# Value products over five steps in the second attention stage, and a new order of POOL's cuts and of the mixing stage's helpers

### What does this kernel compute?

```python
# 1: attention with a cumulative bias
scores = scale * np.matmul(q, k.transpose(0, 1, 3, 2))
cum = np.cumsum(np.maximum(s, 0.0), axis=-1)
bias = -(cum[:, :, :, None] - cum[:, :, None, :])
scores = np.where(causal, -1e9, scores + np.minimum(bias, 0.0))
attn = np.exp(scores - np.max(scores, axis=-1, keepdims=True))
attn = attn / (np.sum(attn, axis=-1, keepdims=True) + 1e-09)
x = merge_heads(np.matmul(attn, v))
# 2: low-rank token mixing (rank 32), then two layers (512 -> 2048 -> 512)
u = x + (x.transpose(0, 2, 1) @ U @ V).transpose(0, 2, 1)
x = u + np.maximum(u @ w_ch1, 0.0) @ w_ch2
# 3: four attention experts, the two best of each token by gate, weighted
for e in range(4):
    a = causal_softmax(scale * (x @ wq[e]) @ (x @ wk[e]).T)
    out += gate(x, e) * ((a @ (x @ wv[e])) @ wo[e])
```

### What does the change do?

In the second attention stage the last key tile's value products stand at step 2 of the group instead of step 1, and the low part is folded at step 3 instead of step 2; the first attention stage keeps both. POOL's cut of a pair takes queries and keys in one copy and one subtraction, except at the very first pair, where keys still go first. In the mixing the first weight piece is split at (0, 4) instead of (1, 2), the second at (3, 3) instead of (1, 4), the first input half at (2, 3) instead of (2, 2), and the second at (3, 0) instead of (2, 4).

```diff
@@ -326,8 +326,6 @@
 
         ORDER = (4, 3, 1, 0, 2)
         BURST = 8
-        PV_STEPS = {(1, 3): (0,), (1, 4): (1,), (2, 0): (2,), (2, 1): (3, 4)}
-        SCALE_STEP = 2
 
 
         FACTORS = slice(384, 512)
@@ -335,6 +333,10 @@
 
         FIRST = slice(NT * TAIL, (NT + 1) * TAIL)
         phA, phC = attention_sems("A"), attention_sems("C")
+
+        phA.pv_steps = {(1, 3): (0,), (1, 4): (1,), (2, 0): (2,), (2, 1): (3, 4)}
+        phC.pv_steps = {(1, 3): (0,), (1, 4): (1,), (2, 0): (2,), (2, 1): (3,), (2, 2): (4,)}
+        phA.scale_step, phC.scale_step = 2, 3
         v_part = sem("v_part")
 
 
@@ -416,9 +418,9 @@
 
         MIXED = ((), (0, 1), (2, 3), (4, 5), (6, 7))
 
-        FIRST_WEIGHTS = {(1, 2): 0, (1, 4): 1}
-
-        FIRST_INPUTS = {(2, 2): 0, (2, 4): 1}
+        FIRST_WEIGHTS = {(0, 4): 0, (3, 3): 1}
+
+        FIRST_INPUTS = {(2, 3): 0, (3, 0): 1}
 
         NC = len(chunks)
 
@@ -679,20 +681,21 @@
             pool.tensor_copy(dst[0], src).then_inc(v_part, 1)
             return dst
 
-        def cut_qk(pool, count, par, arrived, free):
+        def cut_qk(pool, count, k_first, par, arrived, free):
 
             if free is not None:
                 pool.wait_ge(phA.filled, free)
             pool.wait_ge(qk_in[par], arrived)
             hold(pool)
 
-            for w in (1, 0):
-                src = qkn[par][:, w].rearrange("p t h d -> p (t h) d")
-                dst = cut[:, w].rearrange("p t h x d -> p (t h) x d")
-                pool.tensor_copy(dst[:, :, 0, :], src).then_inc(cut_hi, 1)
-                pool.wait_ge(cut_hi, count(w))
+            for ws, end in (((1, 2), 0), ((0, 1), 1)) if k_first else (((0, 2), 1),):
+                src = qkn[par][:, ws[0]:ws[1]].rearrange("p w t h d -> p (w t h) d")
+                dst = cut[:, ws[0]:ws[1]].rearrange("p w t h x d -> p (w t h) x d")
+                more = 1 if k_first else 2
+                pool.tensor_copy(dst[:, :, 0, :], src).then_inc(cut_hi, more)
+                pool.wait_ge(cut_hi, count(end))
                 hold(pool)
-                pool.tensor_tensor(dst[:, :, 1, :], src, dst[:, :, 0, :], ALU.subtract).then_inc(cut_lo, 1)
+                pool.tensor_tensor(dst[:, :, 1, :], src, dst[:, :, 0, :], ALU.subtract).then_inc(cut_lo, more)
 
         @block.gpsimd
         def _(pool):
@@ -736,7 +739,7 @@
             def cut_pair(kind, u, d):
                 part, less = (kind, 0) if u else ("prologue", 0) if kind == "first" else ("middle", 1)
                 c = units(phA, part, ("N", u, "Q", 2))[0]
-                cut_qk(pool, lambda w: at(2 * u + 3 - w, 4, d), 1 - u, at(96, 96, d) if u == 0 else at(144, 96, d),
+                cut_qk(pool, lambda end: at(2 * u + 2 + end, 4, d), kind == "first" and u == 0, 1 - u, at(96, 96, d) if u == 0 else at(144, 96, d),
                        at(c.end - less * phA.per, phA.per, d))
 
             def scale_rows(pair, par):
@@ -1006,7 +1009,7 @@
             if (h, i) == (0, LAG) and exists(d, u - 1):
                 pe_factor_rows(pe, ph, at(u, 2, d))
             pe_transpose(pe, ph, d, 5 * g + i)
-            for (back, step), tiles in PV_STEPS.items():
+            for (back, step), tiles in ph.pv_steps.items():
                 if i == step and exists(d, g - back):
                     pe_pv(pe, ph, d, g - back, tiles)
 
@@ -1027,10 +1030,10 @@
             d = ph.bodies
             for m in range(LAG):
                 pe_transpose(pe, ph, d, m, 2 * d if m == LAG - 1 else None)
-                if (2, m) in PV_STEPS:
-                    pe_pv(pe, ph, d, -2, PV_STEPS[2, m])
-            if (2, LAG) in PV_STEPS:
-                pe_pv(pe, ph, d, -2, PV_STEPS[2, LAG])
+                if (2, m) in ph.pv_steps:
+                    pe_pv(pe, ph, d, -2, ph.pv_steps[2, m])
+            if (2, LAG) in ph.pv_steps:
+                pe_pv(pe, ph, d, -2, ph.pv_steps[2, LAG])
             between()
             pe.wait_ge(ph.pt_lo, 20 * d)
             pe_first_queries(pe, ph, d, -1, ptp[0]).then_inc(ph.transposed, 1)
@@ -1328,7 +1331,7 @@
         def act_step(act, ph, c, d, u, h, i):
             g = 2 * u + h
             act_pt(act, ph, d, NT * g + i)
-            if i == SCALE_STEP and exists(d, g - 2):
+            if i == ph.scale_step and exists(d, g - 2):
                 act_low_part(act, ph, d, g - 2)
             act_exp(act, ph, c, d, NT * g + i)
 
@@ -1443,7 +1446,7 @@
                             if n % 2:
                                 mixed_out((b - 1) * 2 * DT + n)
                     if (b, t) in FIRST_WEIGHTS:
-                        if b == 1:
+                        if b == 0:
 
                             act.wait_ge(phA.scaled, 2 * BODIES_A)
                         weights(FIRST_WEIGHTS[b, t])
@@ -1715,7 +1718,7 @@
                         dve_pt(dve, phA, d, NT * g + i)
                         if (h, i) == (0, LAG - 1) and exists(d, u - 1):
                             dve_invert(dve, phA, d, u)
-                        if i == SCALE_STEP and exists(d, g - 2):
+                        if i == phA.scale_step and exists(d, g - 2):
                             dve_add(dve, phA, d, g - 2)
                     elif x[0] == "N":
                         natural_unit(c, d, x)
@@ -1867,7 +1870,7 @@
                             dve_invert(dve, phC, d, u, gate_w[:, :, 2 - 2 * u:4 - 2 * u])
                         if (u, h, i) == (0, 1, 3):
                             gate_inverse(d)
-                        if i == SCALE_STEP and exists(d, g - 2):
+                        if i == phC.scale_step and exists(d, g - 2):
                             dve_add(dve, phC, d, g - 2)
                     elif x_[0] in "QK":
                         qk_unit(c, d, x_)
```

### What did one profiled run look like?

How to read it: one execution, slowest core, us unless ns; L and a number is a source line. 1 busy time by engine, 2 the same in 40 slices (tenths; PEclk the granted TensorE clock), 3 DMA queues, 4 the chain that set the end, 5 groups by cost and what they waited for, 6 DMA issues and landing times.

```text
span 944.5 us, 16980 instructions
## 1 busy us (share of the span) xinstructions
PE 882.3 (93%) x5229; PEld 745.4 (79%) x5229; DVE 480.2 (51%) x1245; ACT 449.8 (48%) x1154; POOL 236.8 (25%) x333
## 2 busy tenths in 40 slices
PE   7988998889888899999999999999999898999987
PEld 4777777777776788888888888888999787888876
DVE  6787887888877543231131113111334657475553
ACT  5777777777776422211111111111133667576664
POOL 3535536355443100000000000000003627071421
PEclk9999999999999999999999999999999999999989
DMA  8645555455411133400000000000001111212111
GB/s 199 159 127 154 143 135 151 123 154 138 113 42 55 45 111 102 100 1 1 1 0 1 1 1 1 0 1 1 1 1 26 26 39 39 83 43 71 48 55 67
DMA packets 94384, 60.42 MB, mean 64 GB/s; under 512 B 68214, under 2 KB 76636, under 8 KB 94332
## 3 DMA queue, kind: packets, MB, share of 16 engines
q1 hardware_dynamic: 93132, 59.44, 23.2%
q10 hardware_dynamic: 1200, 0.30, 0.1%
HBM read 41.24 MB, written 4.91 MB: 49 GB/s over the span
## 4 chain that ended last, share of the span: by engine, by line
PE 83%; issue 6%; DVE 4%; ACT 3%; SPq 2%; DMA 1%; DVEq 0%; ACTq 0%
PE slot L924 11%; PE slot L926 11%; PE slot L925 11%; PE ptp L968 8%; PE ptp L924 7%; PE ptp L926 7%; PE ptp L925 7%; PE O L998 6%; PE slot L948 5%; PE slot L949 4%; PE slot L1057 1%; PE ptp L982 1%; PE slot L952 1%; PE slot L1062 1%; SPq L509 1%
## 5 line engine op out<-in xcount | busy, mean ns | idle before, releaser
L1465 ACT ACTIVATE hhi<-ptp 128x512 fp32r<-128x512 f32 (+1 forms) x80 | 44.4, 555 | 318.9 <-PE ptp L926 318.9
L1792 DVE SCALAR_TENSOR_TENSOR hlo<-ptp,hhi 128x512 fp32r<-128x512 f32 (+1 forms) x80 | 51.0, 638 | 277.4 <-ACT hhi L1465 277.4
L1295 ACT ACTIVATE Pb<-biased,row_min 64x576 f32<-64x576 f32 (+4 forms) x240 | 144.9, 604 | 79.7 <-DVE row_min L1580 77.9
L968 PE MATMUL ptp<-identf,Pb 128*128 128x128 f32 (+1 forms) x720 | 113.5, 266 | 33.6 <-issue 31.7
L1591 DVE TENSOR_TENSOR PTlo<-ptp,PThi 128x320 fp32r<-128x320 f32 (+4 forms) x240 | 116.2, 485 | 21.2 <-ACT PThi L1308 16.1
L924 PE MATMUL slot<-hhi,w2hi 128*128 128x512 f32 (+1 forms) x320 | 117.8, 368 | 0.3 <-DVE hlo L1792 0.3
L926 PE MATMUL ptp<-uhi,w1lo 128*128 128x512 f32 (+1 forms) x320 | 117.7, 368 | 0.0
L924 PE MATMUL ptp<-uhi,w1hi 128*128 128x512 f32 (+1 forms) x320 | 117.7, 368 | 0.0
L926 PE MATMUL slot<-hhi,w2lo 128*128 128x512 f32 (+1 forms) x320 | 117.7, 368 | 0.0
L925 PE MATMUL ptp<-ulo,w1hi 128*128 128x512 f32 (+1 forms) x320 | 117.7, 368 | 0.0
L925 PE MATMUL slot<-hlo,w2hi 128*128 128x512 f32 (+1 forms) x320 | 117.7, 368 | 0.0
(11 more groups left out here) (186 smaller groups left out, 1781.9 us busy)
## 6 DMA issues: line engine op xcount, KB each, us to landing
KX<-QK SPq DMA_DIRECT2D x46, 288.0 KB, 3.9
ncum<-neg_cum SPq DMA_DIRECT2D x32, 288.0 KB, 3.7
norm<-factors SPq DMA_DIRECT2D x46, 144.0 KB, 3.0
qkn<-in_q SPq DMA_DIRECT2D x32, 128.0 KB, 2.9
vn<-in_v SPq DMA_DIRECT2D x32, 128.0 KB, 2.9
w1raw<-in_moe_w_ch SPq DMA_DIRECT2D x16, 256.0 KB, 2.6
w2raw<-in_moe_w_ch SPq DMA_DIRECT2D x16, 256.0 KB, 3.0
out<-osb SPq DMA_DIRECT2D x16, 256.0 KB, 2.0
```

Of the source, the lines that this page charges most:

```text
L968: last = pe.transpose(ptp[n % 2][:, j * w:(j + 1) * w], Pb[i][0:w, j * P:(j + 1) * P], identf[0:w, 0:w])
L1295: act.activation(Pb[i][0:w, 0:n], biased[0:w, m % 2, 0:n], ACT.Exp, bias=row_min[0:w, m % 10:m % 10 + 1], scale=-1.0, accum_out=row_sum[u] ...
L1792: dve.scalar_tensor_tensor(out=hlo[f % 2][:, 0:n], in0=hidden_bank(c, f), scalar=0.0, in1=hhi[f % 2][:, 0:n], op0=ALU.max, op1=ALU.subtrac ...
```

### How long did it take before?

| what | value |
|---|---|
| time, three runs | 943.79, 945.78, 945.93 us |
| profiled execution: its time, its span | 946.27 us, 944.5 us |
| busy share of the span: TensorE (PE), VectorE (DVE), ScalarE (ACT), POOL | 93%, 51%, 48%, 25% |
| chain that ended last, by engine | PE 83%, issue 6%, DVE 4%, ACT 3% |
| mean granted TensorE clock, whole span | 0.989 |
| 300 to 330 us: PE busy, granted clock | 25.67 of 30.00 us, 0.94 |
| 735 to 925 us: PE idle before its transposes of Pb (L968), "issue" | 10.9 us, 21 times, longest 1.4 us |

### Faster or slower?

The edit hardly moved the run time (-0.3%).

After the change the kernel took 942.62 us, the median of 19 runs (940.42 to 947.82), against 946.86 us (941.94 to 951.16) for 19 runs before. The ratio is 0.997, 95% interval 0.9956 to 0.9984: about 2.8 us faster (0.003 of 946.9), between 1.5 and 4.2 us. The two medians lie 4.2 us apart.

The account below looks back on a forecast made before the run. The prediction took TensorE, busy 93% of the span, to bound the kernel. From 945.8 us it took 4 us for the mixing, nothing for the first attention stage, and added 0.5 us for the second: 942.3 us, between 939.5 and 946.0.

Parts of the forecast that it names:

- all three terms of the sum: Mixing a gain of 4 us, first attention stage nothing, second attention stage a loss of 0.5 us.
- The first attention stage, forecast at nothing: POOL's merged cut of K and Q: K's slack shrinks from about 3 us to 0.6 us, no change in time.
- The mixing, forecast at a gain of 4 us: Between attention and two-layer stage: 5.9 us of waits and low clock back, less about 1.1 and 0.8 us.
- round trips: Mixing, last batch: quicker than before, it gives about 0.8 us of the gain back.
- The clock part: Mixing: products behind the longest wait ran at a lower granted clock; about 1.5 us was to come back.
- The second attention stage, forecast at a loss of 0.5 us: Last value product behind the next transposes: ScalarE's first high part perhaps 0.3 us later; 0.5 us charged in all.
- The way to the other side: Later release reaches TensorE in 16 groups, 4.8 us; POOL's longer cut costs 3 us: 949.6 us; slower by over 0.3%: 0.12.
- The cut's price: First attention stage: POOL's cut of K and Q as one copy and one subtraction takes 4.7 us.

### Why was the prediction right, and where its parts were not?

The forecast was 942.3 us from 945.8, a gain of 3.5 us, in a range of 939.5 to 946.0. The measured median is 942.62 us against 946.86 us before. That is a gain of 4.2 us by the medians and of 2.8 us by the ratio, 0.997 (1.5 to 4.2). Direction and size came out, but all three terms of the sum were wrong and the errors cancelled: that the number came true is luck.

**The first attention stage, forecast at nothing.** The prediction priced the merged cut (4.7 us of POOL work), saw that keys would still be ready in time, and concluded that nothing changes. This is the step that missed, and here lies the main cause of the measured outcome. With the cut merged alone the kernel took 940.39 us against 946.70 us, ratio 0.9941 (0.992 to 0.9963), which is 5.6 us; 3.5 us of it lie in this stage's trace, and a higher mean granted clock, which can't be put down to the cut, gave about 1.6 us. The merged cut saves POOL about 0.4 us in each pair, so its last operation there, a 1.4 us multiplication, ends earlier relative to VectorE's work. VectorE's addition to ten columns, needed for the inverse that TensorE transposes, had been held until that multiplication ended: 0.64 us instead of 0.16 us in every second pair, 0.3 us in most others. After the change it took 0.24 us in every second pair and 0.16 us in the others, TensorE's waits for the inverse fell from 6.3 to 2.6 us, two pairs took 33.1 instead of 33.6 us, and the stage 243.5 instead of 246.8 us. When one POOL instruction of 0.42 us put most of the delay back and the merged cut stayed, the addition took 0.52 us, two pairs 33.35 us, and the stage 245.0 us. The prediction had looked at who waits for the cut, and not at what POOL does behind it and whom that holds up. The row to look at was there: the same instruction of the same shape with 0.16 and 0.64 us.

**The mixing, forecast at a gain of 4 us.** TensorE's waits came out better than forecast. The prediction took out 4.4 us of waits for the mixed tile (tst) and for the additions to xT, and charged 1.1 us for the first weight piece and 0.8 us for round trips, 2.5 us net. The waits fell from 5.4 to 2.1 us, 3.3 us, and the mixing from 37.6 to 34.8 us; the wait behind the first weight piece was 0.46 us. The clock part missed. The prediction wanted 1.5 us back from low clock, but in the profile after the change the low stretch was longer and reached into the two-layer stage, which took 1.2 us more for the same products, so that both stages together gained 1.6 us. Against an execution with the old order and an equally long low stretch (435.8 us) they gained 3.1 us. With the new order alone the kernel's ratio was 0.9991 (0.997 to 1.0013), which doesn't show a gain; with the granted clock of each execution reckoned out, an estimated 2.2 us are left.

**The second attention stage, forecast at a loss of 0.5 us.** This term was off by a factor of ten: with this part alone the kernel took 951.53 us against 946.70 us, ratio 1.006 (1.0039 to 1.0081), 5.7 us slower. The way to the other side that the prediction named put 4.8 us on this part, close in size, but by a later release of ScalarE that reaches TensorE in each of 16 groups. The traces don't show that: none of TensorE's waits in this stage is for ScalarE. They show two other things.

The larger one is the granted clock. The last stretch, from the last transpose of inverse sums to the end, ran at 0.70 to 0.74 in all four profiled executions with the last key tile's value product moved (the full change among them), and TensorE was busy 14.5 to 14.8 us with the same 52 products. In the four others the busy time was 10.5 to 10.6 us at 0.95 to 0.97 in three, and 11.9 us at 0.87 in that of the kernel before. In all executions the mean granted clock was 0.984 with only this part changed, in each of its three forms, against 0.987 to 0.988 before, which is about 3 to 4 us. The smaller one is a hold. POOL's and VectorE's work shift against each other, so that POOL's operations lie across VectorE's small ones: a product of ten columns took 1.34 instead of 0.38 us, and the last addition 1.33 instead of 0.17 us, with waits of TensorE of 0.8 and 1.4 us behind them. With the clock reckoned out, an estimated 1.2 us of the loss are left.

When POOL's last subtraction waited for VectorE's last inverse, so that this hold was gone, TensorE's wait was 0.25 us and the low clock stayed, in an execution that was the slowest of twelve. With the value product moved and the fold left where it was, the kernel was as slow (952.17 us, ratio 1.0057). So the product's place causes the loss, and the later fold isn't needed for it. Why the clock falls there isn't settled. TensorE's idle times of 0.96 and 0.17 us just ahead of that transpose are the same in both kinds of execution. What the four stretches at 0.70 to 0.74 have ahead of them and the others don't is a longer wait for the inverses before these (1.25 to 1.54 us instead of 1.02 us), about 20 us earlier, and one idle time of 0.3 us between. No run tests whether these matter.

**The sum.** The three ratios measured alone multiply to 0.9992; together the parts gave 0.997. Each has an interval of about 0.2% to either side, so this is no contradiction, and no proof that the parts add up either. At full clock the parts add up to a gain of 5.2 us by the estimate, and the full change, with 928.9 us against 933.3, gained 4.4 us; the two agree within more than 1 us of uncertainty. The full change is 2.2 us slower than the merged cut alone by the medians, 942.62 against 940.39 us, measured beside different runs of the kernel before.

The cut's price as a step of its own was well read, a little too high. Its copy of 1,280 columns took 1.25 us and its subtraction 2.93 us with 0.18 to 0.26 us between them, 4.4 us against the 4.7 forecast. The four operations before took 4.85 us from the first start to the last end. That 0.4 us, with the shift behind it, is what the kernel lived on.

### What carries over to other kernels?

When work on POOL gets longer, shorter or later, look at VectorE's instructions of the same line and shape for lengths that differ: a small SBUF operation that takes several times its usual length and ends with a POOL operation is being held. The hold shows as busy time of that instruction, and only what waits behind it shows a wait. If its result is on TensorE's path, look at where POOL's operations end, and not only at how long they are. Compare executions by their granted clock as well: two profiles of the same code differed by 3 us in two stages by the clock alone (432.7 and 435.8 us). And a change made of three parts needs a run of each part: here one gained 5.6 us, one lost 5.7 us, and the sum, with some 2 us from a third, looked like a forecast come true.

### What did the runs show of the hardware?

- A VectorE addition of 128x10 fp32 in SBUF took 0.16 us alone and up to 1.37 us while POOL ran a tensor operation of 1.4 to 1.6 us; it ended about 0.03 us after POOL's. A VectorE product of two SBUF operands of 128x10 took 0.18 us alone and 1.35 us against a POOL subtraction. The reciprocal between them took 0.22 us in every case, also where a POOL copy or subtraction ran beside it. The Trainium skill (VectorE: DVE Perf Modes, section "Mode 2×_2P — use both read ports for one tensor") counts a scalar operation on fp32 data in SBUF among those that use both ports; the held addition is of that kind.
- Merging POOL's operations saves some, but not much: two copies of 640 columns took 0.72 us each and one of 1,280 took 1.25 us; two subtractions took 1.54 us each and one took 2.93 us.
- A small move of work can go with a lower granted clock in a later stretch. With one value product moved by a step, the last 18.8 to 19.4 us ran at 0.70 to 0.74 in four of four profiled executions, and without it at 0.87 to 0.97 in four of four. In two of the four with the low clock TensorE's last waits ahead of it were the same as in the others (0.96, 0.17 and 0.25 us).
